# Fused clustered attention, rational FFN and soft MoE on one core: maxima one unit sooner and sent by ScalarE's queue, eleven places for expert weights

### What is the reference?

```python
# attention: batch 2, heads 8, seq 768, head_dim 64, 16 clusters; q and k meet only within a cluster
q_assign = argmax(q_n . centroids_n);  k_assign = argmax(k_n . centroids_n)
scores = where(q_assign == k_assign, scale * q @ k.T, -1e9)
attn = exp(scores - scores.max(-1));  attn /= attn.sum(-1) + 1e-9
x = (attn @ v) as (1536 tokens, 512)
# rational FFN, d_ff 2048
h = x @ w_in;  g = P(h) / (Q(|h|) + 1e-6);  x = g @ w_out
# soft MoE: 8 experts of 4 slots, w1 (8, 512, 1024), w2 (8, 1024, 512)
logits = x @ phi
slot_input = softmax(logits, tokens).T @ x
slot_out[e] = relu(slot_input[e] @ w1[e]) @ w2[e]
out = softmax(logits, slots) @ slot_out
```

### What was edited?

The maxima of every pair are formed one unit sooner in the step (`OFF` 3 to 2), and each `mrow` is sent from ScalarE's queue, in its program order, in place of SyncE's. Six maxima of pair 0 move from step 0 into step -1; the cluster work of pair 1 moves to later units, and in step 0 the preparation of pair 2 comes two units later. The MoE's weights get an eleventh buffer (`wex`, over x), loaded once the slot inputs are formed; some tiles change places for it. The transposes of the combination weights come later, and the first half of the gathering of slots comes ahead of the last unit.

```diff
-    W_FIRST = (8, 9, 10, 11)
+    W_FIRST = (4, 5, 6, 7)
-    NRING = NEARLY + NCK + NWEB + 1
+    NRING = NEARLY + NCK + NWEB + 2
...
+        wex = sb("wex", [P, KD * F2])
...
+        def prep_place(s, u):
+            return u - 2 if s == 0 else u
-        OFF = 3
+        OFF = 2
         def max_tiles(s, u):
             if s == -1:
-                return [(0, 3 * (u - 4) + j) for j in range(3)] if 4 <= u < 8 else []
-            if s == 0 and u < 4:
-                return [(0, NHM + 3 * u + j) for j in range(3)]
-            if s == 0 and u < 6:
-                return [(1, 3 * (u - 4) + j) for j in range(3)]
+                k0 = 3 * (u - 4) if u < 8 else 3 * (u - 5)
+                return [(0, k0 + j) for j in range(3)] if 4 <= u < 8 or u in (9, 10) else []
+            if s == 0 and u < 2:
+                return [(0, NHM + 6 + 3 * u + j) for j in range(3)]
+            if s == 0 and u < 11:
+                return [(1, 3 * (u - 5) + j) for j in range(3)] if u >= 5 else []
...
-            if s == 0 and u == 4:
+            if s == 0 and u == 2:
                 return 0, 1
-            if 0 <= s < NP - 1 and u == 9:
+            if 0 <= s < NP - 1 and u == (9 if s == 0 else OFF + 6):
                 return s + 1, 0
...
         def sync_moe(sp):
             sp.wait_ge(lg_ready, 1)
+            load_ew(sp, NRING - 2)
+            sp.wait_ge(si_ready, 1)
             load_ew(sp, NRING - 1)
...
+            pick_slots(0)
+            layer2(LAST)
+            last = pick_slots(1)
...
@@ SyncE @@
-                    if s >= 1:
-                        send_m(sp, s, 1)
...
-                    if s >= 0 and m is not None:
-                        send_m(sp, m, 0)
@@ TensorE @@
+                        if s == 0 and u == 2:
+                            oh_item(1, 0)
+                            oh_item(1, 1)
                         if r is not None:
-                            if u < 4:
-                                raw_item(r, u // 2, u % 2)
-                            elif u < 6:
-                                cluster_item(r, u - 4)
-                            elif u == 6:
-                                nat_item(r)
-                            elif u in (8, 9):
-                                oh_item(r, u - 8)
+                            v_ = prep_place(s, u)
+                            if 0 <= v_ < 4:
+                                raw_item(r, v_ // 2, v_ % 2)
+                            elif s == -1:
+                                if u in (9, 10):
+                                    cluster_item(r, u - 9)
+                                elif u == 11:
+                                    nat_item(r)
+                            elif v_ in (4, 5):
+                                cluster_item(r, v_ - 4)
+                            elif v_ == 6:
+                                nat_item(r)
+                            elif v_ in (8, 9):
+                                oh_item(r, v_ - 8)
@@ ScalarE @@
-                        if s == -1 and u == 9:
+                        if s == -1 and u == 8:
                             act.wait_ge(filled, NFILL)
                             send_m(act, 0, 0)
-                        if s == 0 and u == 5:
-                            send_m(act, 0, 1)
+                        if s >= 0 and u == OFF + 1:
+                            send_m(act, s, 1)
+                        if s >= 0 and m is not None and u == (10 if s == 0 else OFF + 7):
+                            send_m(act, m, 0)
@@ VectorE @@
+                            if s == 0 and u == 0 and j == 1:
+                                first = argmax_best(1) or argmax_first(1)
+                            if s == 0 and (u == 0 and j == 2 or u == 1 and j < 2):
+                                next(first)
```

More of the change, by code:

```diff
@@ L104, in clustered_attention_rational_ffn_soft_moe @@
         xs.close()
[L105 to L108, removed]
+        wex = sb("wex", [P, KD * F2])
+        hrel0 = sb("hrel0", [P, F2])
+        hT0 = sb("hT0", [P, KF2, P])
+        assert KD * F2 + F2 + KF2 * P == KD * B * S
         phi_sb = sb("phi_sb", [P, KD, SLOTS])
@@ L150, in clustered_attention_rational_ffn_soft_moe @@
         web = sb("web", [P, NWEB, KD * F2])
-        wec = sb("wec", [P, NCK, KD * F2])
+        wec = [sb("wec0", [P, KD * F2])]
+        mid = ExitStack()
+        wec.append(sb("wec1", [P, KD * F2], F32, mid))
+        mid.close()
+        hrel1 = sb("hrel1", [P, F2])
+        hT1 = sb("hT1", [P, KF2, P])
+        cT = sb("cT", [3 * SLOTS, NTILE, P], F32R)
+        beside = sb("beside", [P, KD * F2 - F2 - KF2 * P - NTILE * P])
+        wec.append(sb("wec2", [P, KD * F2]))
+        assert NCK == 3
+        hrel, hT = (hrel0, hrel1), (hT0, hT1)
         assert KD * F2 == 2 * KD * TOK
@@ L183, in clustered_attention_rational_ffn_soft_moe @@
         s3 = sb("s3", [3 * SLOTS, DM], F32R)
-        so = hrel[:, 0, :].rearrange("p (g n) -> p g n", n=DM)
+        so = wec[2][:, 0:NG * DM].rearrange("p (g n) -> p g n", n=DM)
         cex = lgT[:, :].rearrange("p (t c s) -> p t c s", c=NCH, s=SLOTS)
@@ L203, in clbank @@
         def clbank(r, h):
-            return zbank if r == 0 and h == 1 else misc
+            return zbank if r <= 1 and h == 1 else misc
         def ohbank(r, h):
-            return obank if r == 0 and h == 1 else misc
+            return obank if r == 0 and h == 1 else zbank if r == 1 and h == 1 else misc
+        def prep_place(s, u):
+            return u - 2 if s == 0 else u
         mxrow = mbank[1][0:T, HALF:HALF + P]
-        OFF = 3
+        OFF = 2
         def max_tiles(s, u):
             if s == -1:
-                return [(0, 3 * (u - 4) + j) for j in range(3)] if 4 <= u < 8 else []
-            if s == 0 and u < 4:
-                return [(0, NHM + 3 * u + j) for j in range(3)]
-            if s == 0 and u < 6:
-                return [(1, 3 * (u - 4) + j) for j in range(3)]
+                k0 = 3 * (u - 4) if u < 8 else 3 * (u - 5)
[4 more added lines that the diff above has]
+                return [(1, 3 * (u - 5) + j) for j in range(3)] if u >= 5 else []
             if 0 <= s < NP - 1 and u >= OFF:
@@ L315, in ew_buf @@
             if b_ < NEARLY + NCK:
-                return wec[:, b_ - NEARLY, :]
+                return wec[b_ - NEARLY][:, :]
             if b_ < NEARLY + NCK + NWEB:
                 return web[:, b_ - NEARLY - NCK, :]
-            return wet[:, :]
+            return wet[:, :] if b_ == NEARLY + NCK + NWEB else wex[:, :]
         def load_ew(sp, L, part=range(4)):
@@ L447, in combination_transposed @@
                 for c in range(NCH):
-                    last = pe.transpose(bank[5 + i_ % 2][0:96, c * P:(c + 1) * P], c3[:, i_, c, :].bitcast(F32), ident[:, :])
+                    last = pe.transpose(bank[6 - i_ % 2][0:96, c * P:(c + 1) * P], c3[:, i_, c, :].bitcast(F32), ident[:, :])
                 last.then_inc(cT_ready, 1)
@@ L468, in turn @@
                         last = pe.transpose(bank[3 + half][:, f * P:(f + 1) * P],
-                                            hrel[:, g, (4 * half + f) * P:(4 * half + f + 1) * P], ident[:, :])
+                                            hrel[g][:, (4 * half + f) * P:(4 * half + f + 1) * P], ident[:, :])
                     last.then_inc(hT_ready, 1)
@@ L475, in layer2 @@
                     pe.wait_ge(hT_set, 2 * (g + 1))
+                    pe.wait_ge(cT_set, 2 + g)
                 if L < LAST:
@@ L482, in layer2, with pick_slots @@
                         pe.wait_ge(last_in[j], 16)
-                    last = pe.matmul(bank[5 + g][32 * j:32 * j + 32, :], hT[:, g, 2 * c4 + f, 32 * j:32 * j + 32],
+                    last = pe.matmul(bank[5 + g][32 * j:32 * j + 32, :], hT[g][:, 2 * c4 + f, 32 * j:32 * j + 32],
                                      w[:, j, f, :], start=(c4 == 0 and f == 0), stop=(c4 == 3 and f == 1))
                 last.then_inc(ew_used, 1)
[L487 to L493, removed]
+            def pick_slots(g):
+                pe.wait_ge(so_set, g + 1)
+                return pe.matmul(bank[7][0:96, :], pick[:, g, :, :], so[:, g, :], start=(g == 0), stop=(g == NG - 1))
+            for L in range(5):
+                layer1(L)
             turn(0)
             layer1(5)
+            combination_transposed(0)
+            layer1(6)
+            combination_transposed(1)
+            layer1(7)
             combination_transposed(2)
-            layer1(6)
-            layer1(7)
-            pe.wait_ge(cT_set, TH)
             layer2(8)
             turn(1)
-            for L in range(9, LAST + 1):
+            for L in range(9, LAST):
                 layer2(L)
-            for g in range(NG):
-                pe.wait_ge(so_set, g + 1)
-                last = pe.matmul(bank[7][0:96, :], pick[:, g, :, :], so[:, g, :], start=(g == 0), stop=(g == NG - 1))
+            pick_slots(0)
+            layer2(LAST)
+            last = pick_slots(1)
             last.then_inc(sf_ready, 1)
```

(55 more changed lines are left out.)

### What does the profiler show before the change?

How to read it: one execution, slowest core, us unless ns; L and a number is a source line. 1 busy time by engine, 2 the same in 40 slices (tenths; PEclk the granted TensorE clock), 3 DMA queues, 4 the chain that set the end, 5 groups by cost and what they waited for, 6 DMA issues and landing times.

```text
span 648.4 us, 8492 instructions
## 1 busy us (share of the span) xinstructions
PE 584.7 (90%) x2893; PEld 391.9 (60%) x2893; DVE 460.3 (71%) x788; ACT 354.4 (55%) x644; POOL 190.8 (29%) x140
## 2 busy tenths in 40 slices
PE   3668899989898989899999999999999999978974
PEld 1345555546464645544788887888888888853311
DVE  4556567656766656576899999999999999953103
ACT  5225466646666655575766666666666666631202
POOL 8535486848585849550000000000000000000000
PEclk9999799979999989899999999999999999998988
DMA  7788677876868483236277777675556755595985
GB/s 158 204 187 276 172 229 197 250 177 192 234 200 228 158 220 132 77 131 259 97 288 289 285 289 289 241 256 195 191 191 224 293 194 194 191 326 200 386 315 194
DMA packets 74986, 142.79 MB, mean 220 GB/s; under 512 B 31840, under 2 KB 42176, under 8 KB 68800
## 3 DMA queue, kind: packets, MB, share of 16 engines
q1 hardware_dynamic: 71640, 141.43, 66.6%
q10 hardware_dynamic: 3304, 0.83, 0.7%
HBM read 101.81 MB, written 19.92 MB: 188 GB/s over the span
## 4 chain that ended last, share of the span: by engine, by line
PE 53%; DVE 16%; POOL 9%; issue 7%; DMA 5%; SPq 4%; ACT 4%; DVEq 0%; POOLq 0%; ACTq 0%
PE bank L789 13%; PE bank L776 13%; PE bank L1057 7%; PE bank L1071 6%; POOL psm L923 5%; PE bank L1034 4%; DMA ops<-mrow 3%; POOL ops L947 3%; PE bank L457 2%; DVE hd L732 2%; DVE gh L729 2%; DVE hd L735 2%; DVE gl L738 2%; DVE hw L712 2%; DMA wec<-in_moe_w_dram 2%
## 5 line engine op out<-in xcount | busy, mean ns | idle before, releaser
L1306 DVE TENSOR_REDUCE pmax<-bank 128x1 f32<-128x384 f32 x192 | 103.5, 553 | 71.3 <-PE bank L1034 71.0
L776 PE MATMUL bank<-xhl,wr 128*128 128x512 f32 x576 | 138.5, 390 | 0.0
L1153 ACT ACTIVATE pr<-bank 128x384 f32<-128x384 f32 x192 | 91.2, 495 | 70.1 <-PE bank L1057 67.1
L1057 PE MATMUL bank<-ops 128*128 128x384 f32 x384 | 111.3, 376 | 16.4 <-DMA ops<-mrow 16.4
L776 PEld LDWEIGHTS bank<-xhl,wr 128*128 128x128 f32 x576 | 107.9, 188 | 23.7 <-DMA wr<-w_kept_dram 0.7
L789 PE MATMUL bank<-wr,gh 128*128 128x512 f32 x384 | 118.4, 389 | 0.0
L923 POOL TENSOR_TENSOR psm<-pr,psm 128x768 f32<-128x768 f32 x56 | 102.3, 1826 | 23.6 <-ACT pr L1153 21.9
L1057 PEld LDWEIGHTS bank<-ops 128*128 128x128 f32 x384 | 67.1, 198 | 48.9 <-DMA ops<-mrow 21.9
L1071 PE MATMUL bank<-pr,vn 128*64 128x384 f32 x384 | 86.4, 530 | 0.0
L789 PEld LDWEIGHTS bank<-wr,gh 128*128 128x128 f32 x384 | 72.1, 188 | 14.9
L789 PE MATMUL bank<-wr,gl 128*128 128x512 f32 x192 | 75.2, 391 | 4.2 <-DVE gl L738 2.9
(11 more groups left out here) (156 smaller groups left out, 673.7 us busy)
## 6 DMA issues: line engine op xcount, KB each, us to landing
wr<-w_kept_dram SPq DMA_DIRECT2D x48, 1024.0 KB, 4.8
w_kept_dram<-wsplit SPq DMA_DIRECT2D x32, 512.0 KB, 4.5
wea<-in_moe_w_dram SPq DMA_DIRECT2D x32, 512.0 KB, 6.1
wec<-in_moe_w_dram SPq DMA_DIRECT2D x20, 512.0 KB, 6.7
ops<-hi SPq DMA_DIRECT2D x48, 192.0 KB, 4.2
wraw<-in_moe_w_in_dram SPq DMA_DIRECT2D x16, 256.0 KB, 5.2
wraw<-in_moe_w_out_dram SPq DMA_DIRECT2D x16, 256.0 KB, 5.5
web<-in_moe_w_dram SPq DMA_DIRECT2D x8, 512.0 KB, 7.0
```

The costliest lines, as they stand in the source:

```text
L776: last = pe.matmul(hbank[n % HB][:, :], wr[:, n % WR, 0, w_, kd * P:(kd + 1) * P], xhl[:, c, x_, kd, :], start=(i_ == 0), stop=(i_ == len( ...
L1057: last = pe.matmul(dst, ops[:, i % OPR, head, kk, kt * P:(kt + 1) * P], ops[:, i % OPR, head, qq, h * HALF:(h + 1) * HALF], start=(kk == K ...
L1153: act.activation(pr[:, n % PR, head, :], sbank[e % SR][:, 0:HALF], ACT.Exp, scale=SCALE).then_inc(exp_done, 1)
L1306: dve.tensor_reduce(pmax[:, half, rest // 2, rest % 2:rest % 2 + 1], mbank[n % 2][:, 0:HALF], AX.X, ALU.max).then_inc(mx_taken, 1)
```

### How long did it take before?

| what | value |
|---|---|
| time, median of 3 | 645.97 us (645.65 to 651.95) |
| the profiled execution: its time, its span | 650.24 us, 648.4 us |
| TensorE busy (PE) | 584.7 us, 90% |
| VectorE busy (DVE) | 460.3 us, 71% |
| ScalarE busy (ACT) | 354.4 us, 55% |
| GpSimd busy (POOL) | 190.8 us, 29% |
| DMA | 142.79 MB, mean 220 GB/s |

### What was predicted before the run?

The prediction took TensorE to set attention's pace and weights to hold the MoE's end. Savings of 13 (row waits) + 7 (clock) + 2 (first scores) - 4 (sends) + 5 (MoE) = 23 us gave 623 us, range 612 to 636.

### What happened to the run time?

| kernel | median us | runs, lowest to highest |
|---|---|---|
| before | 648.96 | 4, 645.65 to 654.89 |
| changed | 630.06 | 4, 629.97 to 630.32 |

A forecast was written before the change was run, and what follows sets the result against it.

The forecast's parts named there:

- Waits for the row: Attention, unit 6 of each step: 13 of TensorE's 16.4 us of waits for the row of maxima of half 1 saved.
- the clock: Attention, 61 to 305 us: 7 us saved of about 10 us lost to a granted clock of 0.95 to 0.97.
- The way to the first scores: Around step 0: the 6.2 us wait for the one-hot codes of pair 1 leaves this path, 2 us saved.
- ScalarE's sends: Attention: 16 sends of 1.4 us on ScalarE, 14 of them new, partly covered by slack; 4 us charged in all.
- The strongest way to the other side: Every attention step: sends waiting on VectorE's copy delay exponentials 2.5 us twice a step, giving 663 us; slower had chance 0.03.
- The MoE: MoE's end: 5 us saved in all, from the earlier weight stream with the early gather.
- the earlier stream: MoE's end: eleventh unit loads at 590.8 instead of about 595.1 us, so the last units come about 4.3 us sooner.
- the early gathering of slots: MoE: counted with the 4.3 us of the earlier stream to make 5 us saved.

### Why the kernel became 3% faster, and where the prediction was right and wrong

The main cause of the gain is that the row of maxima leaves sooner in each step (2.9 us in step 2, 2.0 to 3.3 us in the others from step 1 on), so that it has landed when unit 6 needs it. Of 16.4 us of waits for it 1.2 us remain; between unit 6 of step 1 and unit 6 of step 7 the kernel saves 18.1 us, 190.7 to 172.7 us. Of these, 9.9 us are the waits themselves (11.1 us there before, 1.15 us after) and 1.2 us is other idle time. The last 7.0 us are TensorE's clock: for the same work the engine was busy for 178.0 us before, with a granted clock of 0.96 over the stretch, and for 171.0 us after, at 1.00. The levels show in single instructions: the four matmuls of a unit's product with v took 1.55 us behind a wait and 0.87 us elsewhere. The Trainium skill ("TensorE: Matmul & The Clock Gate", Part 1: The HAM clock gate) puts the engine at either 1.2 or 2.4 GHz according to how busy it has been. The traces agree: behind the wait of 2.45 us the product took 1.8 times as long.

The prediction: 623 us, range 612 to 636, against 630.06 us. The direction and the range held. Point by point:

- Waits for the row: it took 13 us as saved and 7 us for the clock, 20 us. Measured 15.2 us less of waits, and 7.0 us of clock over the six steps; the stretches that hold them saved 18.1 us, and 5.4 us in units 0 to 6 of step 0 (a wait of 4.3 us, and fewer maxima there). Right. It left open which part does it. Sent by ScalarE's queue but formed as late as before, the kernel took 674.08 us against 644.94; formed one unit sooner but sent by SyncE, 656.14 us. The second of these has the rest of the change in it, with the gap of step 0 told below, so the steps alone are the fair measure: from unit 6 of step 1 to unit 6 of step 7, 207.6 us by the queue alone and 198.6 us by the sooner row alone, against 190.7 us before and 172.7 us with both. Neither part alone gains. ScalarE sends only behind its unit's exponentials, 2.2 us after the row was ready, and SyncE was just 1.2 us late, so that changing the queue alone sends later. SyncE's queue for its part is busy until 11.9 us into the step with stores that wait for GpSimd, whenever the row is ready, so that forming it sooner alone changes nothing. The prediction's estimate that the row would be issued about 2 us sooner holds for both together: 2.9 us.
- The way to the first scores: 2 us forecast from the wait for the one-hot codes of pair 1; 3.7 us measured, and mostly from something else. 3.0 us were there already at the first matmul of the maxima (26.71 before, 23.75 after). The changed kernel also lets SyncE in place of ScalarE load the queries of pair 1 at the start, which the diff as shown leaves out: ScalarE's work on the centroids then begins at 3.86 in place of 5.61 us, and TensorE's first cluster matmuls at 11.32 in place of 13.01 us, 1.7 us. These eight matmuls took 1.51 us in place of 2.77 us, which is 1.3 us of clock, and luck of the execution: in two other kernels with the same start they took 2.77 us. From the first matmul of the maxima to the first scores 0.8 us was gained (18.2 to 17.4 us), and that is all that the codes can have given in this trace. No run divides this part.
- ScalarE's sends: 4 us charged, nothing found on TensorE, which from 101 to 235 us has no idle time. The sends did hold ScalarE up, by 1.0 us once a step, behind the sending of half 0 (5.0 us in five of these waits in that stretch), but it had that much room. At the sends of half 1 it lost nothing: in step 2 it worked on an exponential (0.51 us from 126.07) while the first was issued (0.70 us from 125.83), and the 0.90 us of idle time behind it ended with a matmul; in the kernel before, without the sends, it was idle for 1.12 us at that place. This term was mis-sized.
- The step that failed by omission: "around step 0 the wait for the one-hot codes of pair 1 leaves the way to the first scores". It did, but the prediction followed it on TensorE alone. SyncE's in-order queue waits for the same codes, and held the loads of raw FFN weights behind them; ScalarE, in order too, waited 8.7 us for those weights at unit 6, and TensorE 7.3 us for ScalarE. From unit 6 of step 0 to unit 6 of step 1 it took 44.7 us in place of 34.0, slower clock behind the gap included. With the stores and loads put ahead of the wait for the codes in SyncE's program and nothing else changed, that stretch took 35.5 us and the kernel 620.22 us, against 630.06 us in another series. So 9 to 10 us of the gain were given back there; without this the forecast of 623 would have been 3 us too high.
- That the time stayed in the range owes something to luck: these 10.7 us were not foreseen, and were met in part by 4 us for the sends that did not come, by 3.5 us more at the row than forecast and by 1.7 us more at the start.
- The strongest way to the other side, ScalarE's in-order stream holding up the exponentials, did occur, but once, and by a DMA and not by VectorE's copy.
- The MoE: 4.3 us for the earlier stream and 5 in all. Right in the main: 3.7 us from the slot inputs to the end. With the eleventh buffer's load held back until the first unit was used, that stretch went from 53.9 to 57.6 us, exactly the 57.6 us of the kernel before. The 0.7 us for the early gathering of slots did not come: the kernel with the load held back has it too, and shows nothing of it. The MoE as a whole saved 5.4 us, of which 1.7 us came from the clock in one group of matmuls.

Not settled: the last half step lost 1.5 us (13.5 to 14.9 us), all of it clock (TensorE busy for 12.4 us at 1.00 before, for 13.8 us at 0.89 after). A wait for the last row (1.15 us) comes ahead of it. In the kernel with the stores and loads put ahead there is no such wait and the stretch took 13.5 us at full clock; but the kernel with the sooner row alone waited 1.06 us there and kept the full clock too, so that the wait is not shown to be the cause. And both kernels with one part alone came out 8 to 12 us beyond their expected ranges. The traces show where: with the queue alone TensorE was idle for 15.1 us more from unit 6 of step 1 to unit 6 of step 7; with the sooner row alone the gap of step 0 grew, to 50.7 us for a stretch that takes 44.7 us in the changed kernel, and the steps behind it ran at a granted clock of 0.92. Why that gap grew was not worked out.

### What carries over to other kernels?

When a result has to be formed, sent and landed by a deadline, write the three times down against the deadline for each queue that could send it: a sooner result is worth nothing behind a queue that is busy until a fixed moment, and a freer queue is worth nothing if its program places the send later. When work is moved later on one engine, look up everyone who waits for it, in-order DMA queues above all, and what stands behind that wait: the cost falls on engines that have nothing to do with the work moved. A prefetch whose inputs are long ready (32.5 us here, stored at 59.4) does not belong behind a wait for something else.

### What did the runs show of the hardware that was not expected?

- Sending the row from ScalarE's queue did not make it land sooner. From issue to the start of the waiting unit in step 2 it took 6.8 us by SyncE (before), 7.9 us by SyncE (sooner row alone) and 7.5 us by ScalarE (queue alone), for a row of 1.5 KB, when other transfers were under way; over steps 1 to 5 it was 5.2 to 6.8, 5.0 to 7.9 and 5.9 to 8.2 us. The Trainium skill ("DMA: Bandwidth & Descriptors", Issuing engines are not separate DMA queues) states that DMAs run on the same 16 engines whichever engine issues them, and that a second issuer saves only issue time. The traces agree, in that these times are no shorter by ScalarE's queue. In the changed kernel 6.8 us lay between issue and unit 6 of step 2, with no wait.
- Two DMA issues took ScalarE's sequencer 1.4 to 2.0 us in the changed kernel, and what they cost its arithmetic hung on what was queued around them: nothing where its next instruction had to wait for TensorE anyway (0.90 us idle with the sends, 1.12 us without), and 1.0 us where the next one was ready, as behind the sends of half 0 in the changed kernel.
